# Six raw weight buffers, split gates, spread scatters and tile-wise row stores between a dense feed-forward and a routed expert layer

## The diff under test

The weights of the last second phase get six places in `wraw`: for steps 2 to 9 the loads go to the columns that the first phase no longer needs, steps 2 to 5 are loaded as soon as the first phase's last remainder is made, and the others wait for a place to come free. The first expert weights are loaded after remainders 8 and 10 of the 12 are made. The gate sums run after the remainder of step 6 (`f == 4`), the rest of the gates, as before, after that of step 7 (`f == 5`). Nine scatters follow the remainders of steps 7 to 11, three more come behind them (twelve before the gather, ten until now), and six are left for after it. The last six row tiles are stored one by one, one of them from ScalarE's queue.

```diff
@@ -244,6 +244,8 @@
 
         s_wu = [sem(f"s_wu{i}") for i in range(2)]
         s_wd = [sem(f"s_wd{i}") for i in range(2)]
+        s_wdA = [sem(f"s_wdA{i}") for i in range(2)]
+        s_wdB = [sem(f"s_wdB{i}") for i in range(2)]
         s_S, s_Ha, s_HS, s_Hb, s_La, s_LS, s_Lb = (
             sem("s_S"), sem("s_Ha"), sem("s_HS"), sem("s_Hb"), sem("s_La"), sem("s_LS"), sem("s_Lb"))
         s_Sd = sem("s_Sd")
@@ -311,6 +313,22 @@
         B21, B11, B22, T1, T2, T3, NT4 = range(7)
         X, Y, Z = (6, 1), 0, 7
         SIG, VAL, COPY, SPOT = (2, 3), 5, (7, 1), 4
+        LAST0 = N1 - F1
+        PAIR_AT = (UPC, 0, DM, 0, DM, UPC)
+
+        def down_at(n):
+
+            return UPC if n < LAST0 else PAIR_AT[(n - LAST0) // 2]
+
+        def down_loaded(n):
+
+            pair = (n - LAST0) // 2
+            if n < LAST0 or pair == 0:
+                return s_wd[n % 2], 16 * (n // 2 + 1)
+            if pair == F1 // 2 - 1:
+                return s_wd[n % 2], 16 * (LAST0 // 2 + 2)
+            return (s_wdA if pair % 2 else s_wdB)[n % 2], 16 * (1 if pair < 3 else 2)
+
         COUNT, LOGIT = 1, 7
         NE = EXPERTS * TILES
         STARTS, COUNTS, IDS = slice(0, NE), slice(NE, 2 * NE), slice(2 * NE, 2 * NE + 2 * GCOLS)
@@ -413,17 +431,30 @@
                     sp.dma_start(wraw[:, n % 2, 0:UPC], plane(w_moe1, n % F1)[:, 0:UPC]).then_inc(s_wu[n % 2], 16)
 
             def weights1_down(n):
-                if n < N1:
+
+                f = n - LAST0
+                if f < 2:
                     sp.wait_ge(s_dL, n - 1)
-                    sp.dma_start(wraw[:, n % 2, UPC:W1COLS], plane(w_moe1, n % F1)[:, UPC:W1COLS]).then_inc(s_wd[n % 2], 16)
+                elif f < 6:
+                    sp.wait_ge(s_Lb, N1)
+                elif f < F1 - 2:
+                    sp.wait_ge(s_dL, n - 3)
+                else:
+                    sp.wait_ge(s_dL, n - 9)
+                c = down_at(n)
+                sp.dma_start(wraw[:, n % 2, c:c + DM], plane(w_moe1, n % F1)[:, UPC:W1COLS]).then_inc(down_loaded(n)[0], 16)
 
             def store_y(blk):
 
-                for a in range(1 if blk == BLOCKS - 1 else 2):
+                for a in range(2):
                     r0 = blk * BLOCK + a * HALF
                     rows = y_rows[r0:r0 + HALF, :].rearrange("(t p) d -> p t d", p=P)
-                    sp.wait_ge(s_y, min(blk * 2 * TPH + (a + 1) * TPH, TILES - 2))
+                    sp.wait_ge(s_y, blk * 2 * TPH + (a + 1) * TPH)
                     sp.dma_start(rows, y_sb[:, (2 * blk + a) * TPH:(2 * blk + a + 1) * TPH, :]).then_inc(s_ystore, 16)
+
+            def store_tile(t):
+                sp.dma_start(y_rows[t * P:(t + 1) * P, :], y_sb[:, t, :]).then_inc(s_ystore, 16)
+
             for n in range(2, 4):
                 weights1_up(n)
             sp.wait_ge(s_norm, BATCH)
@@ -448,25 +479,25 @@
                     sp.dma_start(plan_c[:], c_plan).then_inc(s_const, 16)
                     sp.dma_start(rec[:], c_ids).then_inc(s_const, 16)
                 for f in range(F1 - 2):
-                    weights1_down(n0 + f + 4)
+                    if n0 + f + 4 < N1:
+                        weights1_down(n0 + f + 4)
 
             def weights2_up(row, p):
                 sp.dma_start(wraw[:, p, 0:DM], plane(w_moe2, row)[:, 0:DM]).then_inc(s_w2u[p], 16)
             def weights2_down(row, p):
                 sp.dma_start(wraw[:, p, DM:W2COLS], plane(w_moe2, row)[:, DM:W2COLS]).then_inc(s_w2d[p], 16)
-            sp.wait_ge(s_Lb, N1)
+            sp.wait_ge(s_dL, LAST0 + 8)
             for f in range(2):
                 weights2_up(f, f)
+            sp.wait_ge(s_dL, LAST0 + 10)
             for f in range(2):
                 weights2_down(f, f)
-            store_y(BLOCKS - 1)
             for j in range(TPH):
-                t = TILES - TPH + j
-                if j == 0:
-                    sp.wait_ge(s_y, TILES - 2)
-                else:
-                    sp.wait_ge(s_ylast, j)
-                sp.dma_start(y_rows[t * P:(t + 1) * P, :], y_sb[:, t, :]).then_inc(s_ystore, 16)
+                sp.wait_ge(s_y, TILES - 2 * TPH + j + 1)
+                store_tile(TILES - 2 * TPH + j)
+            for j in (1, 2):
+                sp.wait_ge(s_ylast, j)
+                store_tile(TILES - TPH + j)
             sp.wait_ge(s_plan, 1)
             nb = sp.value_load(nblocks[0:1, 0:1], min_val=1, max_val=MAXB)
             with sp.Fori(0, nb) as j:
@@ -555,7 +586,7 @@
                 if n < N1:
                     pool.wait_ge(s_dH, n + 1)
                     for h in range(2):
-                        c, w = slice(h * HK, (h + 1) * HK), slice(UPC + h * HK, UPC + (h + 1) * HK)
+                        c, w = slice(h * HK, (h + 1) * HK), slice(down_at(n) + h * HK, down_at(n) + (h + 1) * HK)
                         i = nc.gpsimd.tensor_tensor(dL[:, n % 2, c], wraw[:, n % 2, w], dH[:, n % 2, c].bitcast(F32), ALU.subtract)
                     i.then_inc(s_dL, 1)
 
@@ -600,7 +631,7 @@
                 nc.gpsimd.tensor_copy(row_noB[:, 0, :], row_no[:]).then_inc(s_small, 1)
                 nc.gpsimd.tensor_copy(pad_idB[:], pad_id[:]).then_inc(s_small, 1)
 
-            def gates():
+            def gate_sums():
 
                 pool.wait_ge(s_exp, 1)
                 for x in range(1, EXPERTS):
@@ -610,6 +641,9 @@
                     nc.gpsimd.tensor_tensor(col[:, 4, :], total, expv[:, x, :], ALU.add).then_inc(s_gates, 1)
                 pool.wait_ge(s_gates, EXPERTS - 1)
                 nc.gpsimd.tensor_scalar(col[:, 4, :], col[:, 4, :], 1e-9, None, ALU.add).then_inc(s_gates, 1)
+
+            def gates():
+
                 pool.wait_ge(s_exp, 2)
                 nc.gpsimd.tensor_scalar(col[:, 3, :], col[:, 3, :], 1.0, None, ALU.add).then_inc(s_gates, 1)
                 pool.wait_ge(s_gates, EXPERTS + 1)
@@ -626,7 +660,8 @@
                         in_=rec[:, t, :], in_offset=None,
                         bounds_check=TABLE - 1, oob_is_err=False).then_inc(s_scat, 16)
 
-            EARLY = TILES // 2 + 1
+            AT_F = {5: range(0, 1), 6: range(1, 3), 7: range(3, 5), 8: range(5, 7), 9: range(7, 9)}
+            EARLY = TILES // 2 + 3
 
             for blk in range(BLOCKS):
                 n0 = blk * F1
@@ -645,10 +680,14 @@
                         low_b(blk + 1, DOWN_B[f])
                     if last and f == 0:
                         route_consts()
+                    if last and f == 4:
+                        gate_sums()
                     if last and f == 5:
                         gates()
                         pool.wait_ge(s_pad, 32)
-            scatter_records(range(EARLY))
+                    if last and f in AT_F:
+                        scatter_records(AT_F[f])
+            scatter_records(range(TILES // 2, EARLY))
 
 
             def load_record(row):
@@ -681,7 +720,7 @@
             nb = pool.value_load(nblocks[0:1, 0:1], min_val=1, max_val=MAXB)
             row = pool.value_load(plan[0:1, 1, 1:2], min_val=0, max_val=EXPERTS * REGION)
             pool.wait_ge(s_ids, 1)
-            pool.wait_ge(s_ystore, 16 * (2 * BLOCKS - 1 + TPH))
+            pool.wait_ge(s_ystore, 16 * (2 * BLOCKS - 2 + 2 * TPH))
             for g in range(GROUPS):
                 pool.indirect_dma_start(
                     out=xg[:, g, :], out_offset=None, in_=y_rows,
@@ -1225,12 +1264,12 @@
             def high_down(n):
 
                 if n < N1:
-                    act.wait_ge(s_wd[n % 2], 16 * (n // 2 + 1))
+                    act.wait_ge(*down_loaded(n))
                     wait(act, s_down, 2 * (n - 1))
                     if n == 0:
                         act.wait_ge(s_rinv, 9)
                         act.wait_ge(s_keep, 1)
-                    S.activation(dH[:, n % 2, :], wraw[:, n % 2, UPC:W1COLS], ACT.Copy).then_inc(s_dH, 1)
+                    S.activation(dH[:, n % 2, :], wraw[:, n % 2, down_at(n):down_at(n) + DM], ACT.Copy).then_inc(s_dH, 1)
 
             def high_hidden(m):
 
@@ -1416,6 +1455,8 @@
                     take_y(blk, 0, j)
             act.wait_ge(s_tile, 1)
             S.activation(y_sb[:, TILES - TPH, :], banks[:, DOWN[1][0], :], ACT.Copy).then_inc(s_y, 1)
+            act.wait_ge(s_y, TILES - 2)
+            act.dma_start(y_rows[(TILES - TPH) * P:(TILES - TPH + 1) * P, :], y_sb[:, TILES - TPH, :]).then_inc(s_ystore, 16)
 
 
 
```

## The computation

```python
x = attn_out.transpose(0, 2, 1, 3).reshape(B * S, H * D)      # 2304 x 512
xn = x / rms * rms_g
g = xn @ w_gate
y = (g * sigmoid(g) * (xn @ w_val)) @ w_out                   # first layer
logits = y @ moe2_w_gate
e_idx = argmax(logits, axis=1)
probs = exp(logits - logits.max(-1)); probs /= probs.sum(-1) + 1e-09
gate_w = probs[arange(N), e_idx]
eom = sigmoid(y @ w_output_gate)
for e in range(8):
    mask = e_idx == e
    h = maximum(y[mask] @ w1[e], 0.0)
    out[mask] = gate_w[mask, None] * eom[mask, e, None] * (h @ w2[e])
```

## The kernel as it stood

| | before |
|---|---|
| median of three runs | 825.74 us |
| profiled execution, its own time | 827.07 us |
| its span in the profile | 825.4 us |
| busy: TensorE / VectorE / ScalarE / GpSimd | 95% / 55% / 52% / 53% |
| chain that ended last: TensorE / GpSimd / DMA / issue | 80% / 7% / 4% / 4% |

### Profiler output for the unedited kernel

How to read it: one execution, slowest core, us unless ns; L and a number is a source line. 1 busy time by engine, 2 the same in 40 slices (tenths; PEclk the granted TensorE clock), 3 DMA queues, 4 the chain that set the end, 5 groups by cost and what they waited for, 6 DMA issues and landing times.

```text
span 825.4 us, 15047 instructions
## 1 busy us (share of the span) xinstructions
PE 786.6 (95%) x5037; PEld 692.4 (84%) x5037; DVE 455.9 (55%) x806; ACT 432.0 (52%) x845; POOL 439.7 (53%) x437
## 2 busy tenths in 40 slices
PE   6998899999999999999999999949999999999995
PEld 5887798997889998788999877638888888888884
DVE  3589665674647667443766546115545455545453
ACT  3576655565665555565655444314544545545543
POOL 3489986796758879674787335552122111311221
PEclk9999999999999999999999999969999999999998
DMA  9984432122202242220223023425455554564553
GB/s 339 327 273 124 157 128 73 52 91 77 64 27 77 70 137 88 77 65 26 78 77 127 27 52 95 96 72 162 152 163 168 173 170 155 166 199 149 157 179 93
DMA packets 48971, 102.88 MB, mean 125 GB/s; under 512 B 7585, under 2 KB 8867, under 8 KB 48518
## 3 DMA queue, kind: packets, MB, share of 16 engines
q1 hardware_dynamic: 43542, 90.61, 34.7%
q0 software_dynamic: 4944, 10.96, 4.6%
q10 hardware_dynamic: 432, 0.63, 0.2%
HBM read 92.71 MB, written 10.40 MB: 125 GB/s over the span
## 4 chain that ended last, share of the span: by engine, by line
PE 80%; POOL 7%; DMA 4%; issue 4%; DVE 1%; ACT 1%; SPq 1%; another core or an unknown queue 1%; POOLq 0%; ACTq 0%; DVEq 0%
PE banks L1594 9%; PE banks L1595 9%; PE banks L1596 9%; PE banks L1823 5%; PE banks L1825 5%; PE banks L1824 5%; PE banks L1656 5%; PE banks L1658 5%; PE banks L1657 5%; PE banks L1580 5%; PE banks L1578 5%; PE banks L1579 5%; POOL AL L545 2%; PE banks L1693 2%; DMA vr<-v_rows 1%
## 5 line engine op out<-in xcount | busy, mean ns | idle before, releaser
L1594 PE MATMUL banks<-BH,AH 128*128 128x384 f32 x504 | 170.6, 338 | 3.9 <-ACT p_m L1263 2.7
L1596 PE MATMUL banks<-BH,AL 128*128 128x384 f32 x504 | 168.6, 334 | 0.0
L1595 PE MATMUL banks<-BL,AH 128*128 128x384 f32 x504 | 168.5, 334 | 0.0
L1594 PEld LDWEIGHTS banks<-BH,AH 128*128 128x128 f32 x504 | 94.6, 188 | 11.3 <-issue 5.0
L545 POOL TENSOR_TENSOR AL<-s_ab,AH 128x1024 fp32r<-128x1024 f32 x36 | 88.7, 2463 | 25.3 <-ACT AH L1217 25.3
L1595 PEld LDWEIGHTS banks<-BL,AH 128*128 128x128 f32 x504 | 94.7, 188 | 0.1
L1596 PEld LDWEIGHTS banks<-BH,AL 128*128 128x128 f32 x504 | 94.6, 188 | 0.0
L559 POOL TENSOR_TENSOR dL<-wraw,dH 128x256 fp32r<-128x256 f32 x72 | 59.9, 852 | 54.3 <-ACT dH L1233 54.1
L1656 PE MATMUL banks<-dH,hidH 128*128 128x512 f32 x216 | 85.5, 396 | 2.4 <-POOL dL L559 1.5
L1657 PE MATMUL banks<-dL,hidH 128*128 128x512 f32 x216 | 84.4, 391 | 0.0
L1658 PE MATMUL banks<-dH,hidL 128*128 128x512 f32 x216 | 84.3, 390 | 0.0
(11 more groups left out here) (194 smaller groups left out, 1655.4 us busy)
## 6 DMA issues: line engine op xcount, KB each, us to landing
wraw<-w_moe SPq DMA_DIRECT2D x168, 256.0 KB, 2.7
wraw<-w_moe SPq DMA_DIRECT2D x36, 512.0 KB, 3.6
vr<-v_rows SPq DMA_DIRECT2D x15, 320.0 KB, 4.8
qt<-q_t SPq DMA_DIRECT2D x16, 288.0 KB, 5.4
kt<-k_t SPq DMA_DIRECT2D x15, 288.0 KB, 4.2
kr<-k_rows SPq DMA_DIRECT2D x16, 256.0 KB, 3.3
y_rows<-y_sb SPq DMA_DIRECT2D x5, 768.0 KB
hid<-w_out_t SPq DMA_DIRECT2D x3, 1024.0 KB, 9.1
```

What stands on the lines that cost most here:

```text
L1594: mm(to, wh, bh, start=first and k == 0, stop=False, skip_group_check=True)
L1595: mm(to, wh, bl, start=False, stop=False, skip_group_check=True)
L1596: i = mm(to, wl, bh, start=False, stop=k == 1, skip_group_check=True)
```

## Forecast, written ahead of the run

Bounds were TensorE in the last second phase, then the y rows' way to device memory and back as gathered rows. Savings of 1.25 + 1.0 + 1.0 = 3.25 us, nearly all on the path, gave 822.5 us, range 819.8 to 825.4.

## On the chip

Faster: a run takes 0.52% less time than it did.

| | before | after |
|---|---|---|
| median | 825.74 us (824.63 to 827.8) | 822.15 us (820.13 to 822.57) |
| profiled execution, its own time | 827.07 us | 822.57 us |
| its span in the profile | 825.4 us | 820.2 us |
| ratio after / before | | 0.9948, 95% interval 0.9929 to 0.9967 |

Both medians are of five runs. The ratio is a gain of 0.52% (0.33% to 0.71%), about 4.3 us; the medians differ by 3.6 us.

What follows compares the result with a forecast made beforehand.

Steps and rivals of the forecast that it cites:

- TensorE's wait: Last second phase: the 1.45 us wait behind the gate arithmetic in GpSimd's queue goes, 0.2 us of new waiting comes, 1.25 us net.
- An earlier first store: Last y tiles: single stores begin 1.0 us earlier than the first store that waits until all three tiles are out.
- The stream without scatters: Store of the last y rows: 7.0 us for 8.0 with nine scatters earlier and a second queue; 4.5 us completion stays.
- The buffers: Last second phase: the freed buffers for weights alone bring nothing.
- The clock: First expert products run at half clock; an earlier gather could spare this, about 2 us more, chance one in four.
- The strongest way to the other side: Second phase: two scatters exceed 1.3 us each, remainders of steps 8 to 11 about a microsecond late each, end 828 us.

## Afterwards

### Why the prediction was right in its total and wrong in one of its terms

What made the kernel faster is the order of work in GpSimd's queue. Most of what the trace shows comes from nine scatters that no longer run beside the store of the last six row tiles: the stretch from the last row tile out of PSUM to the issue of the first gather went from 12.07 to 7.55 us, and with the scatters alone put back behind the last weight remainder it was 11.3 us. So they make 3.8 of the 4.5 us. In the whole time they show as less, and the gates in two steps as more. With them put back the kernel took 824.11 us, where the one before took 827.2 us on that chip, a gain of 0.32% (0.18% to 0.46%) for the 0.52% (0.33% to 0.71%) of the whole change; a kernel with the scatters spread and only two weight buffers took 821.66 us in the same series. Spreading them is thus worth some 2 us. It has a price of its own, 0.8 us in the second phase (49.4 for 48.6 us). The 0.32%, 2.6 us, that stays without it fits the trace of that run: the second phase, where TensorE no longer waits behind the gates, is 1.8 us shorter than before, and the stretch 0.8 us. The gates in two steps also make the spreading affordable: with them in one piece again and all else as changed, the kernel took 827.64 us, and nothing was left of the gain.

**The total.** 822.5 us was forecast, with a range of 819.8 to 825.4 us; 822.15 us came out, a ratio of 0.9948 (0.9929 to 0.9967). The sum held 3.25 us. The ratio gives 4.3 us; the traces give 1.0 us in the second phase and 4.5 us in the stretch to the gather, 5.5 us, inside the interval. That the total is only 0.35 us off is in part luck: one term was 2.5 us too small, and the medians differ by 3.6 us, less than either. The likeliest outcome, a change within 0.5%, was given 0.60, and the measured 0.52% lies just beyond it, with an interval that reaches to both sides.

**TensorE's wait, right in kind.** The prediction had the 1.45 us wait go and 0.2 us of new waiting come, 1.25 us net. 0.5 us came, and the phase went from 50.4 to 49.4 us. It looked for the new wait at step 7, behind the gate sums, priced at 3.9 us; they took 2.8 us and left in time. It came at step 8, behind the first scatter, which takes 1.5 us and has 0.96 us ahead of it.

**An earlier first store, right in the trace.** 1.0 us was forecast, and the first store does start 0.97 us earlier after ScalarE begins on the tiles. With the stores joined again the stretch was 1.3 us longer, but the kernel took 822.79 us, ratio 0.9943 (0.9925 to 0.996), so in the whole time this term isn't shown.

**The stream without scatters, the term that was mis-sized.** The prediction took 7.0 us for 8.0, for nine scatters moved away and a second queue together, and left 4.5 us of completion as it was. In the traces the store packets took 6.2 us for 8.1, and the time from the last of them to the gather's issue fell from 4.2 to 2.7 us: 3.5 us for the 1.0. So both the pace and the "fixed" completion were those of stores with scatters beside them. These are all eight traces, one of each kernel, from the first store packet to the gather's issue, in us. The scatters counted are those whose instruction starts at most 1 us ahead of the first store packet, or later:

| | scatters | store packets | then to the gather | together |
|---|---|---|---|---|
| kernel before, all 18 scatters behind the gathers | 0 | 4.0 | 1.4 | 5.4 |
| changed kernel | 2 | 6.2 | 2.7 | 8.8 |
| changed, gates in one piece | 2 | 7.6 | 1.4 | 9.0 |
| changed, stores joined, SyncE alone | 1 | 6.3 | 2.8 | 9.1 |
| changed, two weight buffers | 2 | 6.6 | 2.7 | 9.3 |
| changed, three more scatters behind | 5 | 5.8 | 3.8 | 9.7 |
| kernel before | 6 | 8.1 | 4.2 | 12.3 |
| changed, scatters put back | 7 | 9.4 | 3.2 | 12.6 |

The last column goes with the scatters and not with the way of storing: single stores from two queues and joined ones from SyncE alone agree within 0.3 us, with few scatters (8.8 and 9.1) and with many (12.6 and 12.3). So the second queue brought nothing that is seen here. The first one or two scatters cost most, 3.4 to 3.9 us, and the changed kernel still pays that. How that sum divides between packets and completion varies from trace to trace.

The bytes don't show the cost; the packets do. This is the part of the DMA view for 527 to 536.5 us of the kernel before, then of the one without scatters ahead of the gathers (queue q1 holds the stores, q0 scatters and gathers: packets, MB, share of 16 engines):

```profile
DMA packets 1059, 1.59 MB, mean 167 GB/s; under 512 B 290, under 2 KB 290, under 8 KB 1058
...
q1 hardware_dynamic: 832, 1.57, 82.9%
q0 software_dynamic: 226, 0.01, 2.0%
```

```profile
q1 hardware_dynamic: 832, 1.57, 42.8%
```

The same 832 store packets occupy the engines for 82.9% of that window beside 226 tiny packets, and for 42.8% without them, although the tiny ones have 2.0% themselves. What they cost is in the time of the others. By what mechanism the store packets get longer isn't settled: no run here separates the engines, the rings and the memory.

The Trainium skill, in "DMA: Bandwidth & Descriptors", section "Queues, rings and completion order", says that each DMA engine takes turns between its queues packet by packet, and that the semaphore write of a DMA is strongly ordered: it lands only after every earlier write of that engine, across its queues. The completion times fit it only in part: 1.4 us with no scatters beside, 2.7 us with two late ones, 3.8 us with five and 4.2 us with six, but also 1.4 us with two in another trace and 3.2 us with seven. The same page, under "Specifications", has transfers below 512 B done by read-modify-write; the 226 packets are of that kind, but no run here tests whether this is what slows the stores.

**The buffers, right.** They were to bring nothing by themselves: with two buffers again the kernel took 821.66 us, ratio 0.9931 (0.9911 to 0.9952), and the second phase 49.5 us.

**The clock, right in its outcome and not in its reason.** TensorE's slow start in the expert loop was to stay with three chances in four; the granted clock is 0.50 (1.2 GHz) there before and after. But the prediction argued that the idle stretch ahead of it shrinks only by some 2 us. TensorE's waits for the first gathers, before and then after (total, times, longest):

```profile
PE banks L1784 <- DMA xg<-y_rows,first_ids: 10.4, 3, 7.6
```

```profile
PE banks L1825 <- DMA xg<-y_rows,first_ids: 6.1, 3, 3.0
```

They shrank by 4.3 us, and the clock was still halved; it was halved too in the kernel with all scatters behind the gathers, where they came to 4.1 us.

**The strongest way to the other side** was two scatters that stretch beyond 1.3 us beside VectorE's work and make the remainders of steps 8 to 11 late. Only the first took longer (1.49 us), the others 0.97 to 1.14 us each, and only step 8 waited. GpSimd was tight in another way: with all gates in front of the first scatter TensorE waited 3.9 us, its clock then fell for seven products, and the second phase was 5.1 us longer, more than the whole gain.

### What to carry to other kernels

Small indirect DMAs are to be priced by what runs beside them, not by their bytes: put them where the DMA engines have nothing urgent to move, and look for that place in the windows of the profile. Moved behind the gathers, the same scatters freed the stores and cost as much again in the expert loop's loads and in a late record (829.33 us, where the kernel before took 825.92 us); they were cheap only in the steps of the dense layer ahead of both, where nine of them cost 0.8 us. The changed kernel still issues two beside its stores, and without any the way from store to gather was 3.4 us shorter; whether these two can be moved ahead as well was not tried. Work that is spread over the queue of an engine that feeds TensorE needs room at each step, so long pieces in that queue have to be cut first.

### What the runs showed of the hardware

- Stores of 1.57 MB from SBUF to device memory ran at 390 GB/s alone (4.0 us) and at about 200 GB/s (8.1 us) beside scatters of 8 bytes a row.
- The time from a stream's last packets to the issue of what waits for it was no constant: 1.4 us alone, 1.4 to 4.2 us with scatters beside it.
- One or two scatters beside the stores lengthened the way from the first store packet to the gather from 5.4 us to 8.8 to 9.3 us; five made it 9.7 us, six or seven 12.3 to 12.6 us.
- A wait of TensorE of 3.9 us in the middle of a busy phase was followed by seven products at half pace (0.43 us for 0.23); waits of 1.45 us and 0.48 us weren't.
- The start of the kernel differs by up to 2.9 us between executions of like code, in part as TensorE ran its first products slowly for longer (1.75 us for 1.17); that is more than half the gain measured here, so a single pair of spans says little.
